# Second layer's short units: w1 staged ahead of the first eviction, second matmul without its lag of one chunk

**Trace summary.** One profiled execution on the slowest core, in us unless ns is written; L12 is line 12 of the kernel. 1 busy time (PEld: TensorE's weight loads), 2 busy tenths in 40 slices (PEclk: granted clock), 3 DMA queues, 4 the chain that ended last, 5 costly groups with the idle time before them and its releaser, 6 DMA issues.

```text
span 2304.8 us, 39955 instructions
## 1 busy us (share of the span) xinstructions
PE 2135.5 (93%) x11440; PEld 1802.0 (78%) x11440; DVE 1697.3 (74%) x3720; ACT 1050.5 (46%) x1907; POOL 1331.4 (58%) x1572
## 2 busy tenths in 40 slices
PE   7999999999999892879999999997669999999986
PEld 5888888888888892868888888887658888888886
DVE  3888888888888577956777777766647777777775
ACT  2111111111111122866767677767546666666664
POOL 1999999999999214044666666645403333333332
PEclk8999999999999655989999999999979999999999
DMA  3111111111111125010111111111431111111110
GB/s 106 46 48 53 49 51 48 50 53 51 48 48 39 64 103 191 0 36 29 42 41 44 42 42 41 43 30 32 115 102 46 44 46 47 43 47 44 36 37 18
DMA packets 97842, 120.72 MB, mean 52 GB/s; under 512 B 15118, under 2 KB 83730, under 8 KB 97586
## 3 DMA queue, kind: packets, MB, share of 16 engines
q1 hardware_dynamic: 76914, 81.72, 12.2%
q0 software_dynamic: 18624, 36.41, 5.6%
q10 hardware_dynamic: 2176, 1.07, 0.2%
HBM read 82.41 MB, written 38.62 MB: 53 GB/s over the span
## 4 chain that ended last, share of the span: by engine, by line
PE 50%; issue 2%; DVE 1%; SPq 1%; ACT 1%; DMA 1%; POOL 0%; ACTq 0%; DVEq 0%; POOLq 0%
PE bank L1520 8%; PE bank L1522 8%; PE bank L1521 8%; PE bank L1190 8%; PE bank L1192 7%; PE bank L1191 7%; PE bank L1228 2%; PE bank L1185 1%; PE bank L1515 1%; PE bank L1557 1%; SPq L1142 1%; DVE w2s L1356 0%; DMA w_next<-w2b 0%; ACT ht L1280 0%; DVE ht L1350 0%
## 5 line engine op out<-in xcount | busy, mean ns | idle before, releaser
L1503 POOL DMA_INDIRECT out<-orow,xg_b x194 | 192.3, 991 | 430.2 <-DVE orow L1666 378.6
L1350 DVE SCALAR_TENSOR_TENSOR ht<-bank,ht 128x512 fp32r<-128x512 f32 x388 | 267.6, 691 | 193.8 <-ACT ht L1280 188.1
L1645 DVE SCALAR_TENSOR_TENSOR ht<-bank,ht 128x512 fp32r<-128x512 f32 x388 | 259.5, 687 | 160.0 <-ACT ht L1597 154.0
L1597 ACT ACTIVATE ht<-bank 128x512 fp32r<-128x512 f32 x388 | 229.3, 600 | 226.1 <-PE bank L1522 224.9
L1280 ACT ACTIVATE ht<-bank 128x512 fp32r<-128x512 f32 x388 | 232.8, 601 | 181.9 <-PE bank L1192 178.1
L1163 POOL DMA_INDIRECT regions<-srow,place_a x194 | 193.0, 995 | 211.4 <-DVE place_a L1431 157.2
L338 ACT ACTIVATE uparts<-us 128x540 fp32r<-128x540 f32 x64 | 41.9, 654 | 589.3 <-PE bank L367 463.8
L1153 POOL DMA_INDIRECT xg_a<-token_rows,pick x194 | 212.5, 1096 | 145.3 <-issue 145.3
L430 DVE TENSOR_TENSOR tmp<-bank,consts 90x512 f32<-90x512 f32 (+1 forms) x320 | 197.0, 616 | 51.8 <-POOL yb L514 38.5
L513 POOL TENSOR_TENSOR side<-tmp 90x256 f32<-90x256 f32 (+1 forms) x320 | 213.0, 666 | 17.2 <-DVE tmp L432 12.8
L514 POOL TENSOR_TENSOR side<-tmp 90x256 f32<-90x256 f32 (+1 forms) x320 | 213.1, 666 | 0.0
(11 more groups left out here) (217 smaller groups left out, 5771.3 us busy)
## 6 DMA issues: line engine op xcount, KB each, us to landing
us<-xc SPq DMA_DIRECT2D x64, 180.0 KB, 2.4
vs<-vc SPq DMA_DIRECT2D x64, 180.0 KB, 2.3
xe<-xc SPq DMA_DIRECT2D x64, 180.0 KB, 2.3
token_rows<-arow SPq DMA_DIRECT2D x18, 640.0 KB, 2.9
xg_b<-regions SPq DMA_DIRECT2D x41, 260.0 KB, 2.9
raw_a<-w1a SPq DMA_DIRECT2D x8, 512.0 KB, 6.4
w_whole<-w2a SPq DMA_DIRECT2D x8, 512.0 KB, 7.5
w_next<-w1b SPq DMA_DIRECT2D x8, 512.0 KB, 10.0
```

The costliest lines, as they stand in the source:

```text
L1350: V.scalar_tensor_tensor(ht[:, 1, cols], bank[:, g % 4, :], 0.0, ht[:, 0, cols].bitcast(F32), ALU.max, ALU.subtract).then_inc(hid_lo, 1)
L1597: nc.scalar.activation(ht[:, 0, 512 * g:512 * g + 512], bank[:, g % 4, :], ACT.Relu).then_inc(hid_hi, 1)
L1645: V.scalar_tensor_tensor(ht[:, 1, cols], bank[:, g % 4, :], 0.0, ht[:, 0, cols].bitcast(F32), ALU.max, ALU.subtract).then_inc(hid_lo, 1)
```

**Starting point.**

| | us |
|---|---|
| time before, median of 3 | 2308.4 (2307.58 to 2309.75) |
| the profiled execution | 2306.57 |
| its span | 2304.8 |
| TensorE busy | 2135.5 (93%) |
| VectorE busy | 1697.3 (74%) |
| ScalarE busy | 1050.5 (46%) |
| GpSimd busy | 1331.4 (58%) |

**Reference program.**

```python
def _moe2_ref(x, w_gate, w_output_gate, w1, w2) -> np.ndarray:
    ...
    e_idx = np.argmax(logits, axis=1)
    ...
    eom = 1.0 / (1.0 + np.exp(-(x @ w_output_gate)))
    out = np.zeros((N, D), dtype=np.float32)
    for e in range(E):
        mask = e_idx == e
        ...
        h = np.maximum(x[mask] @ w1[e], 0.0)
        ye = h @ w2[e]
        out[mask] = gate_w[mask, None] * eom[mask, e, None] * ye
    return out.astype(np.float32)
```

**Modification.** For short units only: on ScalarE the copy of the next unit's w1 (`stage_w1(i + 1)`) goes ahead of the eviction of group 0, and on VectorE its low half (`split_w1(i + 1)`) goes from behind group 1 to ahead of group 0. On TensorE the second product of the unit before starts in slot g 0 instead of g 1, so that one group of it follows each group of the first product; the turn of the next unit's x goes ahead of it. Slots of long units keep their order.

```diff
+def behind(i, g):
+
+    per = groups_of(i - 1) // groups_of(i)
+    if i < QUADS and g < 2:
+        return range(0, 2 * g)
+    return range(g * per, (g + 1) * per)
@@ tensor @@
             if i < UNITS:
                 layer1(i, g)
-            if 1 <= i <= UNITS and g:
-                per = groups_of(i - 1) // groups_of(i)
-                for k in range(g * per if g > 1 else 0, (g + 1) * per):
-                    layer2(i - 1, k)
             if g == 0 and i + 1 < UNITS:
                 turn(i + 1)
+            if 1 <= i <= UNITS:
+                for k in behind(i, g):
+                    layer2(i - 1, k)
             if g == 1 and 0 <= i - 2 < UNITS:
                 turn_rows(i - 2)
@@ scalar @@
             if g == 0 and 0 <= i - 2 < UNITS:
                 keep_y(i - 2)
+            quad = i < QUADS
+            if g == 0 and not quad and i + 1 < UNITS:
+                stage_w1(i + 1)
             if i < UNITS:
                 keep_hidden(i, g)
             if g == 0 and i + 1 < UNITS:
                 keep_x(i + 1)
-                stage_w1(i + 1)
+                if quad:
+                    stage_w1(i + 1)
             if g == 1 and i < UNITS:
                 stage_w2(i)
@@ vector @@
             quad = i < QUADS
+            if g == 0 and not quad and i + 1 < UNITS:
+                split_w1(i + 1)
             if i < UNITS:
                 keep_hidden(i, g)
             if g == 1 and i + 1 < UNITS:
                 keep_x(i + 1)
-            if g == (2 if quad else 1) and i + 1 < UNITS:
+            if g == 2 and quad and i + 1 < UNITS:
                 split_w1(i + 1)
             if g == (3 if quad else 2) and i < UNITS:
                 split_w2(i)
```

**Outcome.** New time over old: 0.9974, so close to no change.

| | before | after |
|---|---|---|
| median, us | 2307.58 (15 runs, 2305.68 to 2309.84) | 2301.49 (15 runs, 2298.41 to 2305.13) |
| ratio after to before | | 0.9974, 95% interval 0.9966 to 0.9982 |
| profiled execution, us | 2306.57 | 2301.19 |
| its span, us | 2304.8 | 2299.4 |
| TensorE busy, us | 2135.5 | 2135.8 |

A forecast was written before the change was run, and what follows sets the result against it. TensorE was held 0.89 us per 7.36 us short unit by VectorE's late w1 split; afterwards a loop of 3.9 us, evictions, w2 split and hand-overs gives 6.6 us, saving 0.75 us times thirteen, 9.8 us: 2298.5 us, range 2294.5 to 2303.5.

The forecast's parts named there:

- this pause: TensorE in the second layer's short units: stands 0.89 us a unit until VectorE's w1 split ends; thirteen pauses make 12.0 us.
- a loop: Short units after the change: first to third second-product chunk, both evictions, w2 split, hand-overs; 6.6 us a unit.
- start of first to end of third chunk: TensorE's part of the loop: five chunks of 0.73 us and a transpose pair of 0.25 us, 3.9 us.
- ScalarE's eviction, VectorE's eviction, w2 split: Loop part behind the third chunk: 0.60, 0.69 and 1.22 us, 2.51 us in all.
- hand-overs: Passing of work between engines in the loop through the w2 split, about 0.2 us a unit.
- the transpose pair: TensorE work between first and third second-product chunk, counted in the loop's 3.9 us with 0.25 us.
- What TensorE alone would need: Short unit without pause and pipeline drain: 6.3 us, 1.05 us less, at best 14 us in thirteen units, 2294.5 us.
- How many units gain: Second layer's short units: 0.75 us gained in each of thirteen, 9.8 us.
- the passage from long to short units: Where long units pass into short ones: the 9.8 us gain may be a few tenths less or more.
- The rival: VectorE's first eviction behind the w1 split: unit loop 7.4 us or more, kernel 2309 us or slightly more; chance of slower 0.04.

**Why the prediction was right in direction and too high in the gain.**

The forecast was 2298.5 us, a gain of 9.8 us; measured were 2301.49 us, 6 us less than before, inside the range of 2294.5 to 2303.5. The change staged w1 earlier and also removed TensorE's lag of one chunk. The early w1 is the main cause of the gain: alone it brought 13.9 us (2308.17 to 2294.23). The lag's removal took more than half of that back. A period below is the time from one steady short unit to the next, a chunk the part of a product for one group.

**What bounded the kernel.** The forecast said that in the short units TensorE waited 0.89 us a unit for VectorE's low half of w1, the split, and that moving copy and split ahead of the first eviction would take this pause away. That was right: the pause (12.0 us in thirteen places) is gone. With the w1 move alone, TensorE's old order kept, the period fell from 7.36 to 6.18 us and the kernel took 2294.23 us against 2308.17 (ratio 0.9934). This is the main cause of the gain: w1 is staged early enough. The forecast took the w1 split's hold on the first product for all that bound the unit. The trace before shows a second hold in a tie with it: the second product started 0.07 us behind the end of the w2 split (2213.15, 2213.22), which stood in VectorE's queue behind the w1 split. Moving the w1 split removed both.

**What the second half of the change did.** The forecast took the changed kernel's unit to be set by a loop: first chunk of the second product to third chunk, ScalarE's eviction, VectorE's eviction, w2 split, first chunk of the next unit's second product. That loop exists and is the main cause of what is missing from the 13.9 us of the w1 move. With the lag of one chunk removed alone, the kernel took 2309.49 us against 2308.17, no difference, at the old period of 7.36 us. With both halves the period is 6.82 us, 0.64 us worse than with the w1 move alone. Starting the second product one chunk sooner asks for w2 one chunk sooner and stretches the way from the first to the third chunk, which sit now between chunks of the first product: 4.06 us against 3.25 us with the lag kept. With the other parts of the loop, 2.75 us, that is 6.81 us, more than the 6.18 us that TensorE needs, against 6.00 us, less than it. With the w2 copy moved out of the chain the period stayed at 6.82 us, so the third chunk was one true holder of the third eviction; with the w2 split moved ahead of that eviction it fell to 6.55 us.

**The size of the loop.** The terms of the forecast against the trace of the kernel after:

| term | forecast, us | measured, us |
|---|---|---|
| start of first to end of third chunk | 3.9 | 4.06 |
| ScalarE's eviction, VectorE's eviction, w2 split | 2.51 | 0.60 + 0.69 + 1.23 = 2.52 |
| hand-overs | 0.2 | 0.10 + 0.03 + 0.05 + 0.05 = 0.23 |
| period | 6.6 | 6.81 |

The first term was mis-sized. It was built from TensorE's time for chunks in a stream, where one matmul follows the other at 0.12 us; but the third chunk has to end before ScalarE may read it, and its last matmul is drawn 0.28 us long, 0.16 us more. From the start of the first chunk to the start of what follows the third it is 3.90 us in the kernel after (2205.52 to 2209.42), just the forecast's term; a chunk took 0.72 us instead of 0.73 and the transpose pair 0.22 instead of 0.25, and 0.10 us came back behind the pause, where the first matmul is followed by the next only after 0.22 us. In this loop the last matmul counts at full length: ScalarE's eviction started 0.38 us behind the last matmul's start (2209.30, 2209.68). The Trainium skill, in TensorE: Matmul & The Clock Gate, section "Step-by-step: what each phase is for", says that the last column still needs some 128 cycles to pass through the array and that a stream hides this drain while a single matmul cannot; the trace agrees in kind, with 0.28 against 0.12 us. In size it does not: 128 cycles at 2.4 GHz are 0.05 us, an estimate from that page's figure, and the sum needs the 0.16 us of the trace. The 0.28 us is an end modelled by the profile; the eviction's start behind it is measured.

**What TensorE alone would need.** The forecast said 6.3 us a unit and thus at best 14 us in thirteen units. With the w1 move alone TensorE did not wait in any steady unit and needed 6.18 us. The sum had been taken from 6.47 us of work in the old schedule less the 0.16 us of the last matmul. In that schedule the first matmul behind the pause and the one that came just behind the w2 split were each followed after 0.19 us instead of 0.12 (2211.51 to 2211.70, 2205.88 to 2206.07), which accounts for the difference of about 0.13 us; with the w1 move alone, where no operand is late, neither shows.

**How many units gain.** The forecast multiplied by thirteen. Eleven steady units gave 6.32 us, 0.57 us each; the two that lead in gave 1.26 us; the first short unit cost 0.59 us and the last 0.74 us. Both costs belong to TensorE's new order, as the same two stretches in the other traces show. From the last long unit's w2 split to the first short one's it is 11.39 us before and with the w1 move alone, 11.98 us after and 12.00 us with the lag removed alone; into the last unit it is 6.08 and 6.10 us against 6.82 and 6.81 us. How the first one comes about was not taken apart. The last unit has no w1 of a successor to stage, so it had no pause before (6.08 us) and now pays the loop (6.82 us). The forecast had left a few tenths for the passage from long to short units and nothing for the last unit. Thirteen times the shortfall of the period (0.75 - 0.57) is 2.3 us. The other four stretches sum to -0.07 us where the forecast had two more full gains of 0.57, which is 1.2 us: 9.8 - 2.3 - 1.2 = 6.3 us.

**The rival.** The forecast named VectorE's in-order queue as the danger, the w1 split standing ahead of the first eviction. The Trainium skill, same page, section "Architectural detail: the array is 16× 32×32, not 1× 128×128", calls the queues of ScalarE and VectorE strict FIFO, and the trace agrees: after the change VectorE's first eviction starts at 2207.45, at the end of the w1 split (2206.32 to 2207.53), though ScalarE's half of it was done at 2207.20. Here that did no harm: the w1 move alone has the same order on VectorE and runs at 6.18 us. What mattered in that queue was another place, the w2 split behind the third eviction.

**A part that the forecast did not see.** In the changed kernel the read of the expert's offset stands in the profile's chain with 0.15 us in ScalarE's queue and 0.19 us in VectorE's. With both reads put ahead of the eviction before them the period was 6.67 us instead of 6.82. On VectorE the split came 0.13 us sooner behind the eviction. The forecast's sum did not miss by this, since it counted the full length of the eviction (0.69 us) where work without such a read follows after 0.60 us.

Open is how the unit's copy of w2 on ScalarE, which the forecast's loop leaves out, would weigh with the third chunk out of the way. In the changed kernel the two paths end within about 0.05 us of each other: what follows such a copy starts at the earliest 0.95 us behind it, which gives 2208.68 + 0.95 = 2209.63, and the third chunk's end with its hand-over gives 2209.58 + 0.10 = 2209.68, where the eviction starts. Only the copy was taken out. That the forecast lost nothing by leaving it out is luck by that narrow margin.

**What to carry to other kernels.**

When a change takes one late operand away, list what each engine wants next and compute the loop through the next operand with the same rows; here one half of the change gave 14 us and the other took about 8 of them back. The lag between the two interleaved products was slack for what is staged between them, and removing it brought nothing, as TensorE was not waiting for the product itself. In a loop across engines count the last matmul of a group at full length, and look at the first and the last unit of a stage by themselves.

**What the runs showed of the hardware.**

- A read of the expert's offset into a register is not always hidden. In the kernel before, where VectorE was busy up to the third eviction, the w2 split started 0.61 us behind the start of that eviction; in the changed kernel, where VectorE had been idle for 0.62 us, the read stood with 0.19 us in its queue and the split started after 0.74 us; with the read put ahead of the eviction and the same 0.62 us of idle time, after 0.61 us again.
- On VectorE and ScalarE an operation that is ready starts before the one ahead of it is drawn to its end: what follows VectorE's eviction of 0.69 us starts 0.60 us behind it, what follows ScalarE's copy of 1.06 us 0.95 us behind it when it is ready. Sums of full durations are a little too long inside one queue, and right where the result goes to another engine.
- The granted clock was 1.00, the higher of the two levels (2.4 GHz), from 2160 to 2260 us in both kernels, and its mean over the span did not move with the change (0.946 in both profiled executions); no part of the gain comes from the clock.
